# Attention tiles of 64 tokens of two sequences, with 64x32 array tiles, ahead of two expert MLPs

### Which function is being tuned?

```python
for t in range(S):                                   # attention, state[b, h, 48, 48]
    kt, vt, rt = k[:, :, t], v[:, :, t], r[:, :, t]
    cur = np.einsum('bhd,bhe->bhde', u[None] * kt, vt)
    y[:, :, t] = np.einsum('bhd,bhde->bhe', rt, state + cur)
    state = w[None, :, :, None] * state + np.einsum('bhd,bhe->bhde', kt, vt)
# x is y as (3072, 384)
h = x @ moe_w_in;  x = np.maximum(h, 0.0) ** 2 @ moe_w_out
h = x @ moe2_w_in; out = (h - np.tanh(h)) @ moe2_w_out
```

### What does the change do?

From the fifth tile on, a tile holds 64 tokens of each of two sequences instead of 128 of one (the first four tiles keep their form). Its two halves lie in the two row halves of the array: the state is kept as one 48-column block per pair of heads, without the empty blocks beside it, and the products of state, of scores with values, and of keys with values each use 64x32 array tiles, eight side by side. The scores stay in 64x64 array tiles, and those that join tokens of different sequences are not made. The attention output moves to the free columns of the two banks of scores, the keys times values to the bank that was the output's and to one of the hidden values. The state is updated in all tiles but the last two; masking is one instruction per tile; splitting the output takes two instructions on each of ScalarE and VectorE. Waits are added before the scores, before the keys times values, before the second part of the products of scores, and before the first product of the next step. There are new decay tables and constants for 64 tokens, made at the start. The order of the features of the attention output is another, and the host orders the rows of the first weight to match it. The diff, cut:

```diff
@@ -31,6 +31,11 @@
 RK = H * HP
 NATW = 2 * RK + PAIRS * VW
 WARM_UP = 2
+L = 64
+BLOCKS_OF = [
+    [[(0, 0, 0, 0), (1, 0, 80, 1)], [(0, 1, 0, 2), (1, 1, 80, 3)], [(0, 0, 32, 0), (0, 0, 48, 1)], [(0, 1, 32, 2), (0, 1, 48, 3)]],
+    [[(2, 2, 32, 0), (2, 2, 48, 1)], [(2, 3, 32, 2), (2, 3, 48, 3)], [(1, 2, 0, 0), (2, 2, 80, 1)], [(1, 3, 0, 2), (2, 3, 80, 3)]],
+]
 
 
 C5 = 2.0 / 15.0
...
         def scores_of(T):
+            if T >= TPB:
+                return scores_half[T % 2]
             return scores[2] if T == 2 else scores[0] if T == 3 else scores[T % 2]
 
         def decays(T):
...
 
-            return 2 * (T + 1) if T < TPB else 2 * TPB + 4 * (T - TPB + 1)
...
 
         KV_FIRST = [0, 2, 1, 3]
...
+            at = 512 * (T // 2)
             return sc_ps(T)[:, at:at + PAIRS * D]
+
+        def kv_half_ps(T, s):
+
+            bank = y7 if s == 0 else hid1[slot_step(T) % 2]
+            return bank[:, 0:PAIRS * D]
+
+        def sc_at(g, a):
+            return 512 * g + 128 + 256 * (a // 2) + L * (a % 2)
+
+        def y_at(c, quad):
+
+            return 256 * (c + quad // 2)
+
+        def y_rows(T):
+
+            if T < TPB:
+                return [(slice(0, P), y_ps(T)[:, 0:KC * P].rearrange("p (c t) -> p c t", c=KC))]
+            return [(slice(HP * x, HP * x + HP),
+                     sc56[HP * x:HP * x + HP, 256 * x:256 * x + 768].rearrange("p (c t) -> p c t", c=KC)[:, :, 0:P])
+                    for x in range(2)]
 
 
         def odd_banks(T):
...
 
-        LAST_KV = TILES - TPB
+        LAST_KV = TILES - 2
 
 
         LO_POOL = [[0, 2, 6, 7], [1, 3, 5, 7]]
@@ -245,8 +284,8 @@
 
             return TPB * (i + 1) + n // 3 if 0 <= i < BLOCKS - 1 and n % 3 == (2 if i == 0 else 1) and 0 <= n < 12 else None
 
-        def update_at(i, n):
-            return slot_at(i, n - 1)
+        def slot_step(T):
+            return next(FT * i + n for i in range(BLOCKS) for n in range(FT) if slot_at(i, n) == T)
 
         def diagonal_at(i, n):
@@ -365,7 +404,17 @@
                                base=0, pattern=[[-1, P]], channel_multiplier=1).then_inc(s_const, 1)
             pool.affine_select(out=causal[1], in_=causal[1], compare_op=ALU.is_ge, fill=1.0,
                                base=P - 1, pattern=[[-1, P]], channel_multiplier=-1).then_inc(s_const, 1)
-            pool.memset(state_all[:, H * P:], 0.0).then_inc(s_const, 1)
+            pool.memset(causal_half, 0.0).then_inc(s_const, 1)
+            pool.memset(eye_half, 0.0).then_inc(s_const, 1)
+            pool.wait_ge(s_const, 8)
+            for x in range(2):
+                rows = slice(HP * x, HP * x + HP)
+                half = causal_half[rows, :].rearrange("p (o t) -> p o t", o=2)
+                pool.affine_select(out=half, in_=half, compare_op=ALU.is_ge, fill=1.0,
+                                   base=0, pattern=[[0, 2], [-1, L]], channel_multiplier=1).then_inc(s_const, 1)
+                pool.affine_select(out=eye_half[rows, :], in_=eye_half[rows, :], compare_op=ALU.not_equal, fill=1.0,
+                                   base=0, pattern=[[-1, L]], channel_multiplier=1).then_inc(s_const, 1)
+            pool.wait_ge(s_const, 12)
 
...
             def lo1(m):
                 pool.wait_ge(s_gh1, m + 1)
...
-                               y_ps(T)[:, 0:KC * P].rearrange("p (c t) -> p c t", c=KC), ACT.Copy).then_inc(s_xh, 1)
+                for rows, y in y_rows(T):
+                    ins = act.activation(x_h[rows, i % 2, :, P * j:P * j + P], y, ACT.Copy)
+                ins.then_inc(s_xh, 1)
 
             def hi1(m):
                 if m < FT:
...
+            low, high = L // 2, L // 2 + L
+            act.activation(dec_tt_half[:, 0:PAIRS * P].rearrange("p (a s t) -> p a s t", a=PAIRS, s=2),
+                           pow_r[:, :, low:high].unsqueeze(2).to_broadcast([P, PAIRS, 2, L]), ACT.Copy).then_inc(s_half, 1)
+            act.activation(dec_tt_half[:, PAIRS * P:TTW].rearrange("p (a s t) -> p a s t", a=PAIRS, s=2),
+                           pow_r[:, :, high - 1:low - 1:-1].unsqueeze(2).to_broadcast([P, PAIRS, 2, L]),
+                           ACT.Copy).then_inc(s_half, 1)
             hi1(0)
             split_hi(0, 2)
...
             diagonal(TPB)
             hi1(2)
@@ -688,75 +748,109 @@
             def score(T):
                 pe.wait_ge(s_dec, decays(T))
                 after(pe, s_scm, 2 * (T - 1) if T < TPB else masks(T - 1))
-                if T >= TPB:
-                    pe.wait_ge(s_state, min(T if T == TPB else T - 1, LAST_KV))
                 rT, kT, dst = rT_of(T), kT_of(T), sc_ps(T)
+                if T < TPB:
+                    for a in range(PAIRS):
+                        for half in (1, 0):
+                            first = HP * half if a % 2 == 0 else HP - HP * half
+                            for g in range(2):
+                                rows, to = slice(HP * g, HP * g + HP), 512 * g + P * a
+                                mm = pe.matmul(dst[HP * half:HP * half + HP, to + first:to + P],
+                                               kT[rows, a, HP * half:HP * half + HP], rT[rows, a, first:P],
+                                               start=True, stop=True)
+                    mm.then_inc(s_sc, 1)
+                    return
+                if T == TPB:
+                    pe.wait_ge(s_state, TPB)
+                pe.wait_ge(s_xl, T - 1)
                 for a in range(PAIRS):
-                    for half in (1, 0):
-                        first = HP * half if a % 2 == 0 else HP - HP * half
+                    for s in range(2):
+                        keys = slice(L * s, L * s + L)
                         for g in range(2):
-                            rows, to = slice(HP * g, HP * g + HP), 512 * g + P * a
-                            mm = pe.matmul(dst[HP * half:HP * half + HP, to + first:to + P],
-                                           kT[rows, a, HP * half:HP * half + HP], rT[rows, a, first:P],
+                            rows, to = slice(HP * g, HP * g + HP), sc_at(g, a)
+                            mm = pe.matmul(dst[keys, to:to + L], kT[rows, a, keys], rT[rows, a, keys],
                                            start=True, stop=True)
                 mm.then_inc(s_sc, 1)
 
-            def attend(T):
-
-                dst, v, rT, sco, st = y_ps(T), v_of(T), rT_of(T), scores_of(T), state[T % B]
+            def attend_first(T):
+
+                dst, v, sco = y_ps(T), v_of(T), scores_of(T)
                 opened = [False] * 4
-                after(pe, s_xl, T - 1 if T < TPB else T)
-                if T >= TPB:
-                    pe.wait_ge(s_state, max(TPB, T - TPB + 1))
-                    for a in range(PAIRS):
-                        for part in range(3):
-                            c, quad = divmod(3 * a + part, 4)
-                            pe.matmul(dst[32 * quad:32 * quad + 32, P * c:P * c + P],
-                                      st[:, a, 32 * part:32 * part + 32], rT[:, a, :],
-                                      start=not opened[quad], stop=False, skip_group_check=True)
+                after(pe, s_xl, T - 1)
+                pe.wait_ge(s_nat[T], 16)
+                pe.wait_ge(s_scm, masks(T))
+                for g in range(2):
+                    for turn in range(2):
+                        for quad in range(4):
+                            c, x, at, a = BLOCKS_OF[g][quad][turn]
+                            mm = pe.matmul(dst[32 * quad:32 * quad + 32, P * c:P * c + P], v[:, x, at:at + 32],
+                                           sco[:, g, a, :], start=not opened[quad], stop=(g == 1 and turn == 1),
+                                           skip_group_check=True)
                             opened[quad] = True
+                mm.then_inc(s_y, 1)
+
+            def key_value_first(T):
+                pe.wait_ge(s_scm, masks(T))
+                pe.wait_ge(s_kd, kv_count(T))
+                for a in range(PAIRS):
+                    for g in range(2):
+                        mm = pe.matmul(kv_ps(T)[HP * g:HP * g + HP, D * a:D * a + D],
+                                       k_of(T)[:, P * a + HP * g:P * a + HP * g + HP],
+                                       v_head(T, slice(0, P), a, g), start=True, stop=True)
+                mm.then_inc(s_kv, 1)
+
+            def state_part(T):
+
+                rT, pair = rT_of(T), 2 * (T % 2)
+                pe.wait_ge(s_state, max(TPB, T - 1))
+                pe.wait_ge(s_xl, T)
+                for s in range(2):
+                    for turn in range(2):
+                        for quad in range(4):
+                            for g in range(2):
+                                c, x, at, a = BLOCKS_OF[g][quad][turn]
+                                rows, to = slice(HP * g, HP * g + HP), y_at(c, quad) + L * s
+                                pe.matmul(sc56[32 * quad:32 * quad + 32, to:to + L],
```

(185 more changed lines are left out.)

74 lines of the change are left out of this document (48 added, 26 removed).

### What did one profiled run look like?

How to read it: one execution, slowest core, us unless ns; L and a number is a source line. 1 busy time by engine, 2 the same in 40 slices (tenths; PEclk the granted TensorE clock), 3 DMA queues, 4 the chain that set the end, 5 groups by cost and what they waited for, 6 DMA issues and landing times.

```text
span 873.4 us, 15513 instructions
## 1 busy us (share of the span) xinstructions
PE 865.6 (99%) x6105; PEld 714.4 (82%) x6105; DVE 579.3 (66%) x838; ACT 462.9 (53%) x876; POOL 489.8 (56%) x377
## 2 busy tenths in 40 slices
PE   8999999999999999999999999999999999999998
PEld 6788888888888888888888888888888888888886
DVE  8675456646654763553465787787787787787775
ACT  7755232222312322221234868777777777777775
POOL 8756544534543544342348676666666666666664
PEclk9999999999999999999999999999999999999999
DMA  7641112203111130302122000000000100000101
GB/s 272 248 155 60 59 60 97 82 1 119 60 59 60 61 119 1 116 4 109 37 73 73 0 1 1 37 0 1 37 1 0 37 1 1 37 1 1 37 0 37
DMA packets 12312, 47.06 MB, mean 54 GB/s; under 512 B 1488, under 2 KB 2384, under 8 KB 12240
## 3 DMA queue, kind: packets, MB, share of 16 engines
q1 hardware_dynamic: 12096, 45.95, 14.8%
q10 hardware_dynamic: 144, 0.13, 0.0%
HBM read 41.36 MB, written 4.72 MB: 53 GB/s over the span
## 4 chain that ended last, share of the span: by engine, by line
PE 97%; DVE 1%; DMA 1%; POOL 0%; issue 0%; ACT 0%; DVEq 0%
PE acc L665 15%; PE acc L666 15%; PE acc L667 15%; PE hid L666 11%; PE hid L665 11%; PE hid L667 11%; PE sc L667 4%; PE sc L666 4%; PE sc L665 4%; PE y L730 2%; PE sc L699 2%; PE y L714 2%; DMA x2T<-in_nat 1%; PE sc L752 1%; PE hid L672 0%; PE hid L685 0%
## 5 line engine op out<-in xcount | busy, mean ns | idle before, releaser
L397 POOL TENSOR_TENSOR g_l<-g_f,g_h 128x512 fp32r<-128x512 f32 x96 | 126.2, 1315 | 176.1 <-ACT g_h L506 176.1
L665 PE MATMUL acc<-g_h,wout_h 128*128 128x512 f32 x564 | 222.4, 394 | 1.0 <-DVE area L964 1.0
L666 PE MATMUL acc<-g_l,wout_h 128*128 128x512 f32 x564 | 220.0, 390 | 0.0
L667 PE MATMUL acc<-g_h,wout_l 128*128 128x512 f32 x564 | 219.6, 389 | 0.0
L506 ACT ACTIVATE g_h<-g_f 128x512 fp32r<-128x512 f32 x96 | 60.6, 631 | 236.0 <-DVE g_f L986 235.0
L408 POOL TENSOR_TENSOR area<-area 128x512 f32<-128x512 f32 x96 | 126.4, 1317 | 102.5 <-ACT area L524 102.5
L665 PE MATMUL hid<-x_h,win_h 128*128 128x512 f32 (+1 forms) x435 | 169.0, 388 | 0.0
L666 PE MATMUL hid<-x_l,win_h 128*128 128x512 f32 (+1 forms) x435 | 168.7, 388 | 0.0
L667 PE MATMUL hid<-x_h,win_l 128*128 128x512 f32 (+1 forms) x435 | 168.6, 387 | 0.0
L413 POOL TENSOR_TENSOR g_l<-g_f,g_h 128x512 fp32r<-128x512 f32 x95 | 126.6, 1333 | 31.5 <-ACT g_h L539 31.5
L665 PEld LDWEIGHTS acc<-g_h,wout_h 128*128 128x128 f32 x564 | 105.8, 188 | 25.7 <-issue 2.2
(11 more groups left out here) (147 smaller groups left out, 1165.1 us busy)
## 6 DMA issues: line engine op xcount, KB each, us to landing
x2T<-in_nat SPq DMA_DIRECT2D x10, 736.0 KB, 6.0
area<-in_nat SPq DMA_DIRECT2D x10, 736.0 KB, 5.1
x2T<-in_tt SPq DMA_DIRECT2D x10, 512.0 KB, 3.7
area<-in_tt SPq DMA_DIRECT2D x10, 512.0 KB, 3.7
out<-x2T SPq DMA_DIRECT2D x17, 256.0 KB, 2.2
x2T<-in_win SPq DMA_DIRECT2D x4, 768.0 KB, 8.0
x2T<-in_wout SPq DMA_DIRECT2D x4, 768.0 KB, 8.3
area<-in_win SPq DMA_DIRECT2D x4, 768.0 KB, 4.3
```

The source lines that it names most:

```text
L397: pool.tensor_tensor(g_l[:, m % 4, :], g_f[:, m % 2, :], g_h[:, m % 4, :].bitcast(F32), ALU.subtract).then_inc(s_gl1, 1)
L665: pe.matmul(dst, wh, xh, start=first, stop=False)
L666: pe.matmul(dst, wh, xl, start=False, stop=False)
L667: return pe.matmul(dst, wl, xh, start=False, stop=last)
```

### How fast was the old version?

| | |
|---|---|
| time, median of 3 runs | 875.14 us (874.88 to 875.15) |
| span of the profiled execution | 873.4 us |
| TensorE (PE) busy | 865.6 us, 99% of the span, 6105 matmul records |
| TensorE share of the chain that ended last | 97% |
| VectorE (DVE) busy | 579.3 us, 66% |
| ScalarE (ACT) busy | 462.9 us, 53% |
| GpSimd (POOL) busy | 489.8 us, 56% |
| TensorE clock granted | 9 tenths or more in each of the 40 slices |

### Faster or slower?

New time over old: 1.0278, so slower.

The changed kernel takes 899.18 us (median of 4 runs, 897.23 to 902.05) against 875.1 us before: a ratio of 1.0278, 95% interval 1.0258 to 1.0298. It is slower by 24 us; the forecast was 866 us, faster. The span of the profiled execution rose from 873.4 to 898.3 us.

A forecast was written before the change was run, and what follows sets the result against it. TensorE bounds the kernel with 97% of the span; 0.5 us less in 16 slots, 0.2 us in two and about 0.7 us in the last two make 10 us, less about 0.7 us at the start: 866 us, between 856 and 875.

The forecast's parts named there:

- The sum by columns and records: TensorE's 20 attention slots: 3.03 to 2.5 us per full slot at some 8 ns per record, 10 us gained in all.
- The strongest way to slower: Attention slots: TensorE's record rate limit of 10.6 ns, row-half changes and added waits give 3.3 us per slot, 880 us; slower 0.13.
- the chance of 0.13 for slower: Whole kernel: probability given to a slower result, against 0.80 for faster by over 0.2% and 0.07 for within 0.2%.
- The waits on VectorE covered: Attention slots: waits on VectorE should be hidden, with masking one instruction instead of four of 0.44 us; no cost counted.
- The start: Start of the kernel: added transposes and tables cost about 0.7 us.
- The clock: Whole kernel: the prediction names no clock change and gives it no size.
- the forecast's 6.8 ns: Attention slots: 64x32 tiles need a record every 6.8 ns to be held by columns alone; some 8 ns was taken.

### Why was the prediction wrong?

**The main cause.** The changed kernel took 899.18 us against 875.1 us because TensorE, in 13 places in or just behind the dense attention slots, had no instructions to run: 21.8 us of idle time for which the profile names no releaser. TensorE's program comes in blocks of 256 instructions, and all 13 stand at the border of a block: matmuls went on 1.2 to 1.6 us after the end of that block's load, which in 11 of them was still running when the stall began. Before, a slot had 240 matmul and weight load instructions in 3.0 us, and two borders were never crossed less than 4.6 us apart; now it has 448 in 2.6 us, which runs through a block in about 1.5 us. Where the next block had begun to load only 0.6 to 1.4 us behind the matmul at the slot's first border, the slot stalled by 1 us or more at the next; where it had begun 1.8 us or more ahead, because that border lay less than 40 instructions behind the slot's start, it did not.

The runs that moved the borders show that this is the cause. With spare weight loads that put every slot's first border either there or so late that no second one falls inside, no slot stalled at a border (941.8 us, with some 69 us for the loads in it); with 121 of these loads taken out, which put the first border some 100 to 145 instructions behind the start of nearly every slot, 18 of 20 slots stalled, 30.4 us in all, and the time was 983.4 us or more.

The Trainium skill, Advanced Engine Details and Errata, section ISA Cache, states cache lines of 16 KB, 256 instructions, and only two of them: the traces agree with the size, and with no more than one block in hand ahead. The same section gives TensorE 128 KB, eight such blocks; with so much in hand these stalls would not come. The Trainium skill, Runtime: NRT & Kernel Launch, section Instruction fetch mechanics, calls the crossing of a border mostly hidden: so it is before, and here it isn't.

**The sum by columns and records.** A record is a weight load with its matmul, two for a product in float32. The forecast took a slot from 3.03 to about 2.5 us, with some 8 ns for each of its 192 records in 64x32 tiles, and came to 10 us of gain. Measured without a stall, a slot went from 3.04 to 2.84 us, and all slots together would have given 58.7 - 55.4 = 3.3 us. This term was mis-sized threefold: the 64 records of the state took 0.72 us and those of scores times values 0.67 us, in place of 0.53 us each; those of keys times values took 0.55 us. That records more than columns hold these slots was right: half of the columns in 128 of them saved only 0.14 us per slot. This term alone would have left the change some 3 us faster; it does not explain that it is slower.

**The strongest way to slower.** The forecast named a limit of the rate of records, changes of the row half and added waits, with 3.3 us per slot and 880 us. It asked how fast TensorE can run its instructions, never how fast they reach it. The rate was taken as the same in each slot; what came was 2.84 us in six of the 18 full slots and, but for one of 3.35 us, 4.6 to 5.7 us in the others, by their place in the stream. This is the step that failed: the sum puts idle time of TensorE for want of instructions at nothing and gives no reason, and it came to 21.8 us. It also made the chance of 0.13 for slower too small.

**The waits on VectorE covered.** Right: no wait on VectorE appeared in the slots; one slot waited 0.5 us for GpSimd to decay the keys. The start, put at 0.7 us, cost 0.4 us by the first slot's place (42.8 in place of 42.4 us); but that place moved by about 1 us between kernels with the same start (41.8 and 42.8 us in the two with small and with wide matmuls added to the kernel before), so that this cost is not resolved.

**The clock.** It was taken as full throughout. Around the end of two of the stalls, 3.4 us at 1.2 in place of 2.4 GHz began, a loss of some 3.4 us in sum.

**What made it good.** With the keys times values in 64x64 tiles (64 instructions fewer per slot) the kernel took 880.85 us, and with 184 fulfilled waits more, one at a time ahead of big matmuls, which shift the borders away from the slots, 873.06 us: 0.28% faster than before; shorter slots give 1.7 of these 2.2 us (57.0 in place of 58.7 us).

### What carries over to other kernels?

Count the instructions of a dense stretch of small matmuls, not only their columns: a float32 matmul is four instructions (two weight loads, two matmuls). Stretches that ran through 256 of them in 1.4 to 2.7 us stalled at the border, although every operand was there, when the block had begun to load only about when the stretch reached the border before, or later. In 12 of the 13 stalls of the changed kernel it took 3.1 to 3.9 us from one border to the next, the stall included, however fast the instructions were. The same stretches ran through when the first border came in their first 3 to 35 instructions and plain long matmuls stood ahead of them, so that the block was asked for while these still ran. The mark is idle time without a releaser between two records of one line, at a fixed distance in the stream; then use fewer and larger instructions, or move the stretch against the borders with instructions that hide behind long matmuls, one ahead of each. The number of blocks on TensorE's instruction queue, here 64 in place of 48, tells how many borders there are and not whether they stall: the kernel with the spare loads has 68 and no stall.

### What was not expected of the hardware?

- An instruction more can make a kernel faster: 202 instructions added to the version of 880.85 us (for the 184 waits, and others that no longer fit into a matmul) gave 873.06 us.
- Three fulfilled waits (three instructions) ahead of a 512-column matmul stretch its step from 0.23 to 0.34 us, while one costs nothing. Three spare weight loads of 128 columns in bfloat16 stretch it to 0.45 us: a load that no matmul uses still takes 0.075 us of TensorE's time.
- The stalls begin with an offset of the first border of about 40 instructions, not 0, and reach a little behind the slot. The loads of the blocks show why: between slots and in the second MLP they begin up to a little over 40 instructions ahead of the matmul at the border, so TensorE's sequencer is at least that far ahead when a slot begins.
- A block takes long to be of use. Its load lasts 0.9 to 2.2 us, and the first matmul of it came never less than 1.2 us after the load's end. What happens in these 1.2 us no record shows.
- In eight 64x32 tiles, the float32 records of keys times values came every 8.6 ns (0.55 us for 64), those of scores times values and of the state every 10.5 and 11 ns, against 10.6 ns with four 128x32 tiles; the forecast's 6.8 ns, which the columns would have allowed, was not reached. A slot with one change of tile form and back more, and keys times values in 64x64 tiles, was 0.09 us longer. The Trainium skill, TensorEngine Tiling (Array Packing), section Key Properties, says that changing the form drains TensorE; no run here has that cost by itself.
- A stretch at half clock can be long: one of 27.3 us began 0.2 us after a stall of 2.1 us in the kernel in which 18 slots stalled. Why this one lasted eight times as long as the others stays open, as does why a stall is followed by half clock in some places and not in others.
